# The order of up and down products in a fused dynamic convolution and gated MLP: down products behind every pair of up blocks

## What was changed

The table of the down runs is written anew. Slots 1, 5, 7, 9 and 11 have two runs of two halves each behind their up blocks; the run of slot 4 moves into its up block, behind the first pass, as that of slot 2 does already. Group 0 has one run more in its last slot, which group 1 had in its slot 1. The last group has its own table, with the same runs left for the end. The seven convolution steps for the group after next are spread 1, 2, 1, 2, 1, 1 over slots 6 to 11, where they were 1, 1, 1, 1, 2, 2. Of the softmax of later groups (given as group of the four, slot) the maximum moves from (0, 9) to (0, 3) except the first one, the subtraction from (0, 10) to (0, 11), the exponential from (1, 0) to (1, 6), and the sum from (1, 7) to (1, 11).

```diff
-CONV_AHEAD = [0, 0, 0, 0, 0, 0, 1, 1, 1, 1, 2, 2]
+CONV_AHEAD = [0, 0, 0, 0, 0, 0, 1, 2, 1, 2, 1, 1]
...
+LATE_RUN_SLOTS = (2, 4)
 RUNS_IN_SLOT = [
     (),
-    (((-4, 1), (-3, 0)), ((-3, 1), (-2, 0)), ((-2, 1), (-1, 0))),
+    (((-3, 1), (-2, 0)), ((-2, 1), (-1, 0))),
     (((-1, 1),),),
     (((0, 0),),),
     (((0, 1), (1, 0)),),
-    (),
     (((1, 1), (2, 0)), ((2, 1), (3, 0))),
     (),
     (((3, 1), (4, 0)), ((4, 1), (5, 0))),
-    (((5, 1), (6, 0)),),
     (),
-    (((6, 1), (7, 0)), ((7, 1), (8, 0))),
+    (((5, 1), (6, 0)), ((6, 1), (7, 0))),
+    (),
+    (((7, 1), (8, 0)), ((8, 1), (9, 0))),
 ]
...
-RUNS_OF_SECOND = RUNS_IN_SLOT[:8] + [
-    (((3, 1), (4, 0)), ((4, 1), (5, 0)), ((5, 1),)),
-    (((6, 0),),),
-] + RUNS_IN_SLOT[10:]
 RUNS_OF_FIRST = RUNS_IN_SLOT[:5] + [
...
-    (((7, 1), (8, 0)),),
+    (((7, 1), (8, 0)), ((8, 1), (9, 0))),
 ]
+
+RUNS_OF_SECOND = RUNS_IN_SLOT[:8] + [
+    (((5, 1), (6, 0)), ((6, 1),)),
+    (((7, 0),),),
+] + RUNS_IN_SLOT[10:]
+
+RUNS_OF_LAST = RUNS_IN_SLOT[:11] + [(((7, 1), (8, 0)),)]
...
-LATE_RUN_SLOT = 2
...
-MAX_AT, SUB_AT, EXP_AT, SUM_AT, NORM_AT = (0, 9), (0, 10), (1, 0), (1, 7), (2, 3)
+MAX_AT, SUB_AT, EXP_AT, SUM_AT, NORM_AT = (0, 3), (0, 11), (1, 6), (1, 11), (2, 3)
+
+FIRST_MAX_AT = (0, 9)
...
-                    for run in (RUNS_OF_FIRST if first else RUNS_OF_SECOND if n == 1 else RUNS_IN_SLOT)[j]:
+                    for run in (RUNS_OF_FIRST if first else RUNS_OF_SECOND if n == 1 else
+                                RUNS_OF_LAST if n == NG - 1 else RUNS_IN_SLOT)[j]:
...
-                    if j == LATE_RUN_SLOT:
+                    if j in LATE_RUN_SLOTS:
...
-                if at == MAX_AT:
+                if at == (FIRST_MAX_AT if isinstance(c, int) and c == 0 else MAX_AT):
```

## The program it belongs to

```python
# x: 4 x 4096 x 192, weight_gen: 4 x 4096 x 8 x 7, w_gate, w_val: 192 x 1536, w_out: 1536 x 192
w = softmax(weight_gen, axis=-1)                       # 7 taps for each of 8 heads of 24 channels
attn[b, s] = sum_k w[b, s, head, k] * x_pad[b, s + k]  # causal convolution over 7 rows
g = attn @ w_gate
out = (g / (1 + exp(-g)) * (attn @ w_val)) @ w_out     # 16384 tokens
```

## Baseline

| what | value |
|---|---|
| time, median of 3 runs | 1254.56 us (1254.45 to 1254.71) |
| the profiled execution | 1254.51 us |
| span of its trace | 1252.7 us |
| PE busy | 1237.9 us (99%) |
| DVE busy | 983.4 us (78%) |
| ACT busy | 537.5 us (43%) |
| chain that ended last | PE 98%, DVE 2% |
| granted TensorE clock | 0.999 |

### Profiler output for the unedited kernel

How to read it: one execution, slowest core, us unless ns; L and a number is a source line. 1 busy time by engine, 2 the same in 40 slices (tenths; PEclk the granted TensorE clock), 3 DMA queues, 4 the chain that set the end, 5 groups by cost and what they waited for, 6 DMA issues and landing times.

```text
span 1252.7 us, 31952 instructions
## 1 busy us (share of the span) xinstructions
PE 1237.9 (99%) x13119; PEld 1092.4 (87%) x13119; DVE 983.4 (78%) x1352; ACT 537.5 (43%) x901; POOL 6.6 (1%) x14
## 2 busy tenths in 40 slices
PE   6999999999999999999999999999999999999998
PEld 4888888888888888888888888888888888888887
DVE  8999778777878788787788787887778877878743
ACT  5554343443444445334453434543345434344433
POOL 0000000000000000000000000000000000100000
PEclk9999999999999999999999999999999999999999
DMA  9111344432344422444323444224443234442230
GB/s 295 63 46 29 108 119 109 121 88 64 105 108 121 120 57 83 117 109 121 80 78 97 108 122 119 58 83 116 109 121 82 78 96 113 116 111 66 55 82 14
DMA packets 86335, 121.71 MB, mean 97 GB/s; under 512 B 6960, under 2 KB 55344, under 8 KB 86064
## 3 DMA queue, kind: packets, MB, share of 16 engines
q1 hardware_dynamic: 86192, 119.69, 35.9%
HBM read 84.27 MB, written 35.39 MB: 96 GB/s over the span
## 4 chain that ended last, share of the span: by engine, by line
PE 98%; DVE 2%; DMA 0%; ACT 0%; issue 0%; DVEq 0%; ACTq 0%
PE ps L549 62%; PE ps L608 35%; PE ps L550 1%; DVE prod L860 0%; DVE attn L865 0%; DMA probs<-in_weight_gen 0%; PE ps L668 0%; DVE up_lo L946 0%; DVE probs L1016 0%; DVE stat L1014 0%; DVE attn L860 0%; PE ps L518 0%; DVE attn_parts L879 0%; DVE hid_lo L904 0%; DVE out_sb L919 0%
## 5 line engine op out<-in xcount | busy, mean ns | idle before, releaser
L772 ACT ACTIVATE silu<-ps 128x512 f32<-128x512 f32 x384 | 230.1, 599 | 587.5 <-PE ps L549 587.4
L608 PE MATMUL ps<-down_w,hid_hi 64*128 64x384 f32 x3072 | 455.9, 355 | 0.0
L549 PE MATMUL ps<-x_hi,up_hi 64*128 64x512 f32 x1152 | 448.2, 389 | 1.0 <-DVE up_lo L946 0.7
L550 PE MATMUL ps<-x_hi,up_hi 64*128 64x512 f32 x1152 | 448.2, 389 | 0.0
L549 PE MATMUL ps<-x_hi,up_lo 64*128 64x512 f32 x1152 | 446.0, 387 | 0.0
L550 PE MATMUL ps<-x_hi,up_lo 64*128 64x512 f32 x1152 | 446.0, 387 | 0.0
L966 DVE TENSOR_TENSOR hid<-ps,silu 128x512 f32<-128x512 f32 x384 | 263.7, 687 | 198.6 <-PE ps L550 127.8
L608 PE MATMUL ps<-down_w,hid_lo 64*128 64x192 f32 x3072 | 384.8, 247 | 0.0
L549 PE MATMUL ps<-x_lo,up_hi 64*128 64x512 f32 x1152 | 322.6, 386 | 0.0
L550 PE MATMUL ps<-x_lo,up_hi 64*128 64x512 f32 x1152 | 322.6, 386 | 0.0
L608 PEld LDWEIGHTS ps<-down_w,hid_lo 64*128 64x128 f32 x3072 | 292.5, 187 | 8.9
(11 more groups left out here) (70 smaller groups left out, 340.4 us busy)
## 6 DMA issues: line engine op xcount, KB each, us to landing
slab<-in_x SPq DMA_DIRECT2D x29, 960.0 KB
x_hi<-flipped_hi SPq DMA_DIRECT2D x58, 384.0 KB, 5.1
x_lo<-flipped_lo SPq DMA_DIRECT2D x58, 384.0 KB, 7.1
out<-out_sb SPq DMA_DIRECT2D x31, 384.0 KB, 2.4
flipped_hi<-turned_hi SPq DMA_DIRECT2D x116, 96.0 KB, 2.0
flipped_lo<-turned SPq DMA_DIRECT2D x116, 96.0 KB, 2.0
probs<-in_weight_gen SPq DMA_DIRECT2D x1, 2912.0 KB, 17.1
slab<-in_x SPq DMA_DIRECT2D x2, 840.0 KB
```

What stands on the lines that cost most here:

```text
L549: g = nc.tensor.matmul(gate_ps[b], w[LOWER, i, cols], x[par][LOWER, i, :], start=start, stop=stop)
L550: v = nc.tensor.matmul(value_ps[b], w[UPPER, i, cols], x[par][UPPER, upper, :], start=start, stop=stop)
L608: last = nc.tensor.matmul(down_ps[:, place(t), 0:width], part[rows, t * P:(t + 1) * P], down_w[rows, j, 0:width], start=enters and (j, hal ...
L772: nc.scalar.activation(silu[j % 2][:], gate_ps[bank(n, j)], ACT.Silu).then_inc(silu_done, 1)
```

## A guess before measuring

The prediction took TensorE, busy for 99% of the span, to bound the kernel. From 1254.6 us it took 1.1 for better flow and added 0.4 for early waits, giving 1253.8 us, range 1251.8 to 1255.8 us.

## Measured

The kernel needs nearly the same time, 0.26% more.

The changed kernel takes 1257.99 us (median of 10 runs, 1257.62 to 1258.09), against 1254.58 us before (10 runs, 1254.45 to 1254.99). The ratio is 1.0026, with a 95% interval of 1.0018 to 1.0035. It is slower by 3.4 us, outside the predicted range.

What follows compares the result with a forecast made beforehand.

Steps and rivals of the forecast that it cites:

- What bounds the kernel: Whole span: TensorE busy for 99%, waits under a microsecond apart from 9.7 us at the start, none in middle groups.
- The flow of the matmuls: Up blocks behind a lone run of down products, fewer after the change: 0.02 to 0.05 us less a group, 0.6 to 1.5 us in 31 groups.
- The run moved into slot 4: Middle groups, slot 4: the low part of tile 1 is ready at 606.67, the run starts near 607.2, leaving 0.5 us.
- The named danger: Slot 4: the semaphore and a delayed VectorE use up the 0.5 us, so TensorE waits 0.15 us a group.
- The step that failed: Middle groups: ScalarE's shorter waits for down products and VectorE's more even work count for nothing, neither being on the path.
- The early groups: Softmax sum with convolution steps in the last slot of group 1: a short wait of 0 to 1 us, once.
- The counter-case: Slot 4: reserve used up, 0.15 us wait in each of 31 groups, about 1258 us; slower by over 0.2% had chance 0.09.
- The terms of the sum: Whole kernel: 1254.6 us before, less 1.1 for flow, plus 0.4 for early groups, given as 1253.8 us.

## Afterwards

### Why the prediction was wrong

It forecast no measurable change (1253.8 us, 1251.8 to 1255.8); the kernel took 1257.99 us. **The main cause:** in six groups the exponential of the softmax, a block of 3.56 us on ScalarE, makes the low part of hidden tile 7 late just where the new run tables ask for it early; these groups went from 38.25 to 38.66 us, 2.5 us in all. Another 2.0 us were lost between groups 1 and 2, and 1.0 us was won in the other groups.

- **What bounds the kernel** was right: TensorE stays busy for 99% of the span, and each loss that was traced is a wait of TensorE.
- **The flow of the matmuls** was right. The prediction reckoned a gain of 0.02 to 0.05 us a group, since fewer up blocks start behind a lone run of down products; 23 groups went from 38.25 to 38.20 us, 1.0 us in all. With the new run tables alone the undisturbed groups take 38.20 us, and with the old tables and all else changed 38.25, so the gain is that of the tables.
- **The run moved into slot 4** was said to have 0.5 us to spare. In the changed kernel it had 0.57 us in a middle group. The rows that the prediction read for it (606 to 619 us of the trace before) are of a group without an exponential. With the new run tables alone, and the exponential in slot 0, that reserve was used up, and six groups took 38.57 us, 0.37 us more than the undisturbed ones. The named danger was real, but for the old place of the exponential.
- **The step that failed** is the one that put the new places of the softmax and convolution steps at nothing in the middle groups: ScalarE's waits get shorter and VectorE's work is spread more evenly, "but neither was on the path". It left out that a block of ScalarE work, put elsewhere, can bring both engines onto the path. The exponential takes 3.56 us there (two table loads of 1.28 us and 0.95 us of work, one behind the other). Put into slot 6 it makes the silu of slot 7 late; with two convolution steps behind that, the low part of tile 7 is ready at 207.48, and the new table asks for it about 0.2 to 0.3 us earlier, in slot 9. With a copy in the exponential's place, without table loads, the six groups took 38.21 us and the kernel 1254.77 us; with one convolution step moved out of slot 7, 38.29 and 1255.87 us; with the old run tables and all else changed, 38.25 and 1255.08 us. So in these groups it takes all three together: the table loads, the full slot 7, and a table that asks for tile 7 in slot 9.
- **The early groups** were given 0 to 1 us, once, for the softmax sum in the last slot of group 1; the loss was 2.0 us. The sum, behind two convolution steps, makes tile 11 late, and the runs at the start of group 2 take 3.67 us instead of 2.27: this term was mis-sized, at 1.40 us. The other 0.66 us were not foreseen: the exponential in group 1 makes the low part of tile 6 late for slot 8. With the sum of this softmax moved two slots forward, to slot 9, the first loss fell away, but a wait in slot 11 took its place, 1257.37 us in all. With subtraction, exponential and sum of this softmax in their old slots, and one convolution step moved out of slot 7 too, the kernel took 1255.03 us. This interval takes 39.18 us with the new run tables alone, 39.30 us with the new places alone, and 40.85 us with both, against 38.85 us before.
- **The counter-case** was a wait of 0.15 us in slot 4 in each of 31 groups, and about 1258 us. The time came out so, but the path did not: the losses stand in seven intervals and, in the middle groups, in slot 9. That its number fits is chance. The terms of the sum (1254.6 - 1.1 + 0.4) give 1253.9 us, not 1253.8, which changes nothing here.

The Trainium skill (ScalarE: Activation LUTs, section What ACT_TABLE_LOAD costs) states 1283 ns for a table load, and the rows agree (1.28 us). It adds a drain of about 1380 ns to each switch; the rows here show none, since the cast before ends at 198.99, the load runs from 199.01, and the exponential starts at 200.30. The measurement decides: two switches cost 2.6 us here, where twice the two figures of the Trainium skill would be about 5.3 us, an estimate.

What stays open: the kernels with the new tables differ by a few hundredths of a microsecond in their undisturbed groups (38.19 to 38.24 us) with no wait shown; no run isolates it.

### What to carry to other kernels

In a schedule in which the bounding engine never waits, a change of order is judged by the deadline of each buffer that it moves forward, and the deadline is checked in the slots with the rare, long blocks of other engines (here an exponential between two table loads), not in an average slot. A block that is moved must be followed through its engine, which works in order, to the next consumer: here a silu that came 4.68 us behind the last one instead of 2.04 became 2.5 us of idle time on VectorE, and then 0.4 us on TensorE. Two halves of a change are to be tested apart and together: with the new run tables alone the kernel took 1256.30 us, with the new places alone 1255.08 us, and with both 1257.99 us, against 1254.6 us before. Small periodic losses are found by measuring the period of each group, since the list of waits may not show them.

### What the runs showed of the hardware

In the changed kernel the waits of the matmuls for low parts showed 1.5 us in two places, while those of the weight loads showed 4.6 us in ten, and the seven long intervals 4.5 us of loss. The share of busy time of the weight loads (87% before, 94% after, 97% in the kernel with the step moved and the first chunk in its old slots, at 1255.03 us) did not go with the time.
